# Attention pipelined one group deeper: turning and masking the probabilities a group ahead of attending

## The edit

`turn_probs(k+1)` goes ahead of `attend(k)` on PE. On DVE, `mask_turned(0)` stands before the rounds and round k masks group k+1. On ACT, `exps(k+1)` goes ahead of `copy_sinks(k)`. The turned, the masked and the sink probabilities get two buffers each; the second ones lie over banks and tiles that other steps use, so two new waits guard them (`sinks_merged`, `sinks_copied`). `merge(k+2)`, `probs_low(k+1)` and `score(k+3)` stay in their rounds.

```diff
-        own_h, prev_h = (a[:].rearrange("p a b -> p (a b)").bitcast(F16).rearrange("p (n b) -> p n b", n=8)
-                         for a in (own_p, prev_p))
-        sink_h = sb("sink_h", [8 * SINKS, P], F16)
+        sink_h = sb("sink_h", [8 * SINKS, 2, P], F16)
+        warm_rows = sb("warm_rows", [P, E], F32)
...
+        def masked_pair(even, odd):
+            return [a.bitcast(F16).rearrange("p (n b) -> p n b", n=8) for a in (even, odd[:].rearrange("p a b -> p (a b)"))]
+        own_h = masked_pair(y_pair[0][:, 1, :], own_p)
+        prev_h = masked_pair(y_pair[1][:, 1, :], prev_p)
...
-        PT_h = PT_ps[:].rearrange("p a b -> p (a b)").bitcast(F16).rearrange("p (n b) -> p n b", n=8)
+        PT_h = [a.bitcast(F16).rearrange("p (n b) -> p n b", n=8)
+                for a in (SO_ps[:, 1, :], PT_ps[:].rearrange("p a b -> p (a b)"))]
...
             def turn_probs(n):
                 gp = n % 2
                 pe.wait_ge(probs_lo, n + 1)
+                if 2 <= n < ALL - GROUPS + 2:
+                    pe.wait_ge(sinks_merged, n - 1)
                 for part in range(2):
                     for ht in range(4):
-                        pe.transpose(PT_h[:, 4 * part + ht, :], p_hl[gp][:, part, ht, :], identh[:])
+                        pe.transpose(PT_h[gp][:, 4 * part + ht, :], p_hl[gp][:, part, ht, :], identh[:])
+                if n:
+                    pe.wait_ge(sinks_copied, n)
...
-                attend(k)
                 if k + 1 < ALL:
                     turn_probs(k + 1)
+                attend(k)
...
             for k in range(ALL):
-                copy_sinks(k)
                 if k + 1 < ALL:
                     exps(k + 1)
+                copy_sinks(k)
                 if k + GROUPS < ALL:
                     copy_own(k + GROUPS)
...
-                dve.tensor_tensor(own_h, PT_h, own_t[:].unsqueeze(1).to_broadcast([P, 8, P]), ALU.mult)
-                dve.tensor_tensor(prev_h, PT_h, prev_t[:].unsqueeze(1).to_broadcast([P, 8, P]), ALU.mult).then_inc(masked, 1)
+                dve.tensor_tensor(own_h[n % 2], PT_h[n % 2], own_t[:].unsqueeze(1).to_broadcast([P, 8, P]), ALU.mult)
+                dve.tensor_tensor(prev_h[n % 2], PT_h[n % 2], prev_t[:].unsqueeze(1).to_broadcast([P, 8, P]), ALU.mult)\
+                    .then_inc(masked, 1)
...
+            mask_turned(0)
             for k in range(ALL):
                 if k:
                     normalise(k - 1)
-                mask_turned(k)
+                if k + 1 < ALL:
+                    mask_turned(k + 1)
                 if k + 2 < ALL:
                     merge(k + 2)
```

More of the change, by code:

```diff
@@ L264, in build, with SINK_ps @@
         O_ps_bank = pb("O_ps", [P, 512], F32)
-        PT_h = PT_ps[:].rearrange("p a b -> p (a b)").bitcast(F16).rearrange("p (n b) -> p n b", n=8)
+        PT_h = [a.bitcast(F16).rearrange("p (n b) -> p n b", n=8)
+                for a in (SO_ps[:, 1, :], PT_ps[:].rearrange("p a b -> p (a b)"))]
         O_ps = O_ps_bank[:, P:P + 4 * (D + 1)]
         TOP_ps, POW_ps = O_ps_bank[0:2, 0:P], O_ps_bank[:, 400:402]
-        SINK_ps = [bank[:, 404:404 + 2 * SINKS].rearrange("p (ii s) -> p ii s", ii=2) for bank in (O_ps_bank[:], SO_ps[:, 1])]
+        def SINK_ps(n):
+            banks = (O_ps_bank[:], SO_ps[:, 1] if n % 2 == 0 else PT_ps[:].rearrange("p a b -> p (a b)"))
+            return [bank[:, 404:404 + 2 * SINKS].rearrange("p (ii s) -> p ii s", ii=2) for bank in banks]
         FIRST_SINK_ps = [bank[:, 404:404 + NI * SINKS].rearrange("p (i s) -> p i s", i=NI) for bank in (O_ps_bank[:], SO_ps[:, 1])]
@@ L295, in build @@
         probs_ready, probs_turned, masked = sem("probs_ready"), sem("probs_turned"), sem("masked")
-        attended, x_ready = sem("attended"), sem("x_ready")
+        attended, x_ready, sinks_merged = sem("attended"), sem("x_ready"), sem("sinks_merged")
         dve_step, norm_step = sem("dve_step"), sem("norm_step")
@@ L569, in _ @@
                     split_lo_x(t)
-            pool.indirect_dma_start(y_pair[0][:, 1, 0:E], None, noise,
+            pool.indirect_dma_start(warm_rows[:], None, noise,
                                     bass.IndirectOffsetOnAxis(ap=part_i[:, 0:1].bitcast(U32), axis=0)).then_inc(warmed, 16)
@@ L752, in attend @@
                 if n + GROUPS < ALL:
-                    sink_products(SINK_ps, (n + GROUPS) // GROUPS, [2 * g, 2 * g + 1])
+                    sink_products(SINK_ps(n), (n + GROUPS) // GROUPS, [2 * g, 2 * g + 1])
                 for k, rows_of in enumerate((8 * SINKS, 4 * SINKS)):
-                    pe.matmul(O_ps, sink_h[0:rows_of, :],
+                    pe.matmul(O_ps, sink_h[0:rows_of, n % 2, :],
                               v_sink_hl[0:rows_of, p, k].rearrange("p a b -> p (a b)"), start=(k == 0),
@@ L768, in attend @@
                             if i:
-                                pe.matmul(o, prev_h[:, 4 * a + ht, :], v_of(b, i - 1, t), start=False, stop=False,
+                                pe.matmul(o, prev_h[n % 2][:, 4 * a + ht, :], v_of(b, i - 1, t), start=False, stop=False,
                                           skip_group_check=True)
-                            last = pe.matmul(o, own_h[:, 4 * a + ht, :], v_of(b, i, t), start=False,
+                            last = pe.matmul(o, own_h[n % 2][:, 4 * a + ht, :], v_of(b, i, t), start=False,
                                              stop=(ht == 3 and k == 2), skip_group_check=True)
@@ L1048, in copy_sinks @@
                 act.wait_ge(probs_turned, n + 1)
-                act.activation(sink_h[:], ST_ps, ACT.Copy).then_inc(sinks_copied, 1)
+                act.activation(sink_h[:, n % 2, :], ST_ps, ACT.Copy).then_inc(sinks_copied, 1)
             def split_v0():
@@ L1418, in normalise @@
                     for t in range(2):
-                        dve.tensor_tensor(comb[:, t, 2 * g:2 * g + 2, P:W], SINK_ps[t], sink_add[:, t, 2 * g:2 * g + 2, :], ALU.add)
+                        last = dve.tensor_tensor(comb[:, t, 2 * g:2 * g + 2, P:W], SINK_ps(n)[t],
+                                                 sink_add[:, t, 2 * g:2 * g + 2, :], ALU.add)
+                    last.then_inc(sinks_merged, 1)
                 dve.tensor_scalar(sums[:].rearrange("p (t ii e) -> p t ii e", t=2, e=1), o[:, :, :, D:D + 1],
```

## The program it belongs to

```python
B, H, S, D = (2, 8, 768, 64)          # n_sink, window = 4, 128
scores = (1.0 / np.sqrt(D)) * np.matmul(q, k.transpose(0, 1, 3, 2))
rel = pos[:, None] - pos[None, :]
keep = (pos[None, :] < n_sink) | ((rel >= 0) & (rel < window))
scores = np.where(keep, scores, -1000000000.0)
a = np.exp(scores - np.max(scores, axis=-1, keepdims=True))
a = a / (np.sum(a, axis=-1, keepdims=True) + 1e-09)
attn_out = np.matmul(a, v)
x = attn_out.transpose(0, 2, 1, 3).reshape(B * S, H * D)
x = _moe_ref(x=x, **moe_kwargs)       # 8 experts, top 2
return _moe2_ref(x=x, **moe2_kwargs)  # dense, d_ff 2048
```

## Where the time went without the edit

| what | value |
|---|---|
| median of 3 runs | 755.94 us |
| profiled execution | 754.76 us, its span 753.0 us |
| PE busy | 696.6 us (93%) |
| DVE busy | 504.1 us (67%) |
| ACT busy | 315.2 us (42%) |
| POOL busy | 161.4 us (21%) |
| DVE by slice of 18.8 us, first eight slices | 8 7 8 9 8 8 8 8 tenths |
| granted clock of TensorE over the span | 0.964 |

### One profiled run, no edit

How to read it: one execution, slowest core, us unless ns; L and a number is a source line. 1 busy time by engine, 2 the same in 40 slices (tenths; PEclk the granted TensorE clock), 3 DMA queues, 4 the chain that set the end, 5 groups by cost and what they waited for, 6 DMA issues and landing times.

```text
span 753.0 us, 21855 instructions
## 1 busy us (share of the span) xinstructions
PE 696.6 (93%) x7980; PEld 512.9 (68%) x7981; DVE 504.1 (67%) x941; ACT 315.2 (42%) x547; POOL 161.4 (21%) x208
## 2 busy tenths in 40 slices
PE   6988897848799999999999999889999999999998
PEld 5665665737487677766777677577757776777665
DVE  8789888898777857576685778577476733333332
ACT  3666677861442513433341544523543542221221
POOL 2468676402211011201111110332122000000000
PEclk9799997859989999999999999999999999999999
DMA  9943200735856565637465564554232100000001
GB/s 211 243 99 102 44 29 30 253 127 156 213 153 195 173 203 160 202 92 254 113 179 183 170 192 146 190 173 96 57 84 67 32 15 2 29 28 28 23 20 43
DMA packets 105905, 90.48 MB, mean 120 GB/s; under 512 B 79616, under 2 KB 79616, under 8 KB 105856
## 3 DMA queue, kind: packets, MB, share of 16 engines
q1 hardware_dynamic: 57776, 59.51, 25.6%
q10 hardware_dynamic: 43888, 16.67, 9.7%
q0 software_dynamic: 4192, 13.64, 6.3%
HBM read 65.16 MB, written 15.47 MB: 107 GB/s over the span
## 4 chain that ended last, share of the span: by engine, by line
PE 60%; DVE 17%; issue 7%; ACT 6%; SPq 3%; DMA 2%; ACTq 2%; POOL 2%; DVEq 2%; POOLq 0%
PE SO_ps L876 5%; PE SO_ps L877 5%; PE SO_ps L878 5%; PE S_ps L876 4%; PE S_ps L878 4%; PE O_ps L893 4%; PE S_ps L877 4%; PE O_ps L892 4%; PE O_ps L891 4%; PE PT_ps L891 4%; PE PT_ps L893 4%; PE PT_ps L892 4%; DVE w_abs L1435 3%; SPq L447 2%; ACT w_ring L1062 2%
## 5 line engine op out<-in xcount | busy, mean ns | idle before, releaser
L876 PE MATMUL SO_ps<-xT,w_ring 128*128 128x128 f16 x832 | 143.2, 221 | 9.8 <-issue 4.8
L876 PE MATMUL S_ps<-xT,w_ring 128*128 128x128 f16 x832 | 140.8, 219 | 4.6 <-ACT xT L1162 1.3
L877 PE MATMUL SO_ps<-xT,w_ring 128*128 128x128 f16 x832 | 143.1, 221 | 0.0
L878 PE MATMUL SO_ps<-xT,w_ring 128*128 128x128 f16 x832 | 143.1, 221 | 0.0
L878 PE MATMUL S_ps<-xT,w_ring 128*128 128x128 f16 x832 | 140.8, 219 | 0.0
L877 PE MATMUL S_ps<-xT,w_ring 128*128 128x128 f16 x832 | 140.8, 219 | 0.0
L1062 ACT ACTIVATE w_ring<-stages,w_scale 128x1024 f32 (+1 forms) x80 | 85.7, 1137 | 82.3 <-DVE w_scale L1455 47.7
L1470 DVE SCALAR_TENSOR_TENSOR w_ring<-stages,w_scale,w_ring 128x1024 f32 (+1 forms) x80 | 97.7, 1280 | 26.3 <-ACT w_ring L1062 23.0
L876 PEld LDWEIGHTS SO_ps<-xT,w_ring 128*128 128x128 f16 x832 | 82.3, 99 | 15.6 <-issue 11.7
L876 PEld LDWEIGHTS S_ps<-xT,w_ring 128*128 128x128 f16 x832 | 81.4, 98 | 8.9 <-issue 5.4
L877 PEld LDWEIGHTS SO_ps<-xT,w_ring 128*128 128x128 f16 x832 | 82.3, 99 | 1.6
(11 more groups left out here) (343 smaller groups left out, 1217.3 us busy)
## 6 DMA issues: line engine op xcount, KB each, us to landing
stages<-in_moe_w SPq DMA_DIRECT2D x14, 2048.0 KB, 9.1
y_sorted<-y_sb ACTq DMA_DIRECT2D x28, 256.0 KB
stages<-in_moe_w SPq DMA_DIRECT2D x8, 512.0 KB, 3.5
stages<-in_moe_w_in SPq DMA_DIRECT2D x2, 2048.0 KB, 8.1
stages<-in_moe_w_out SPq DMA_DIRECT2D x2, 2048.0 KB, 9.1
x2T<-in_q SPq DMA_DIRECT2D x16, 192.0 KB, 3.3
x2T<-in_k SPq DMA_DIRECT2D x16, 192.0 KB, 3.8
stages<-in_v SPq DMA_DIRECT2D x16, 192.0 KB, 3.8
```

The source lines that it names most:

```text
L876: pe.matmul(h, w_hi_c, xT[parity][:, c, :], start=(c == 0), stop=False)
L877: pe.matmul(h, w_hi_c, xT[parity][:, DC + c, :], start=False, stop=False)
L878: last = pe.matmul(h, w1_v2[:, ring, 1, c, f * P:(f + 1) * P], xT[parity][:, c, :], start=False, stop=(c == DC - 1))
```

## Expected

Bound: a loop through DVE, ACT, POOL and PE, 7.0 us per group. 27 + 22 x 7.0 = 181 us for the last mask against 139.5, less about 1 us afterwards: 755.9 + 41 = 797 us, range 784 to 809.

## Timing with the edit

The edit cost 7.7% of the run time.

The changed kernel took 812.69 us (median of 4 runs, 811.69 to 814.4). Beside the kernel before on the same chips the ratio is 1.0775, interval 1.0726 to 1.0824: 7.7% slower. The forecast was 797 us, 784 to 809. Now and then an execution of the kernel before falls into a second, slower state (764 to 773 us at a lower granted clock); all ratios here leave such runs out, so they need not equal the quotient of the medians.

A forecast was written before the change was run, and what follows sets the result against it.

The forecast's parts named there:

- the turning: PE's transposing of a group's probabilities, one term of the loop, taken as 0.77 us from one group of the kernel before.
- the second mask: DVE's mask of group 1, where the 22 turns start: about 2 us earlier than before, at some 27 us.
- what follows the last mask: The stretch after attention's last mask: keeps its length, less about 1 us for the attending already done.
- The ring and its length: Loop from mask and merge through ACT, POOL and PE to the next mask: 7.0 us per group, 22 turns.
- What lies beside the ring: DVE's normalising and odd jobs in attention: hidden in the 4.4 us that DVE is idle each turn.
- a lower clock: A PE that idles more may get a lower clock, making it longer; named without a size.
- The rival named in the prediction: Merges run ahead of masks after all; group sheds about 0.5 us, some 744 us; within 2%: 0.03, faster: 0.02.

## Afterwards

### Why the prediction had the direction and the mechanism, and missed the size

**The main cause.** The change removed the round of slack between a group's merge and its mask (the masking of its turned, that is transposed, probabilities). On DVE the mask of group k+1 stands ahead of the merge of group k+2, and the very next mask needs what that merge sets off. So mask, merge, exponentials, low half and turning form a ring, run through once per group, and 22 turns of 5.02 us became 22 turns of 7.32 us: 50.6 of the 59.7 us between the two profiles. Exchanging merge and mask in the DVE round of the changed kernel, and nothing else, opened the ring: 763.9 us instead of 812.7 us. Closing such a ring in the kernel before, by one round's delay of the merge, made that kernel 11.0% slower without any part of the change (836.9 us); that ring is longer, since PE attends in it ahead of the turning.

**The steps that failed.** Three terms of the prediction's sum were sized too small, and together they put the time outside the range: the turning, taken at 0.77 us in every turn, cost 6.1 us more over the 22 turns; the second mask, set at 27 us, came 4.4 us later; and what follows the last mask, said to keep its length less 1 us, was 7.8 us longer than that. Each is taken up below.

**The ring and its length: right.** The prediction added 2.65 us on DVE, 2.04 us on ACT, 1.33 us on POOL, 0.77 us of turning and four or five handoffs of 0.05 us to 7.0 us, from one group of the kernel before. At PE's full clock the ring takes 7.04 us. Durations read from a trace in which the chain was hidden held when it became the limit.

**What lies beside the ring: right.** Normalising and the odd jobs of DVE fitted into its idle time. So did a wait that the change made on PE, 12.5 us in all for the copies of the sinks: copying them ahead of the exponentials again left the time at 813.4 us.

**The clock of the turning: the term that was sized too small.** The turning was taken at 0.77 us in every turn. It took about 1.25 us in 13 of the 22 turns, the eight large transposes 1.03 us instead of 0.62. Windows on two turnings of neighbouring turns in the kernel after, start:end and length first, then the busy times of PE, its weight loads, DVE, ACT and POOL with their instructions, then the granted clock:

```profile
51.71:52.49 0.78, 0.78 (x10) 0.61 (x10) 0.00 (x0) 0.09 (x1) 0.78 (x1) 1.00 0.00 0
58.75:60.01 1.26, 1.26 (x10) 0.95 (x10) 0.00 (x0) 0.61 (x2) 1.19 (x2) 0.50 0.00 0
```

The clock was 1.00 in all nine short turnings and 0.50 in all long ones but one (1.21 us at 0.90). Over all 22 turns the granted clock was 0.63, over the same stretch before 0.90. The Trainium skill says in "TensorE: Matmul & The Clock Gate", Part 1, that the array runs at 1.2 GHz or at 2.4 GHz and that activity releases the throttle; the granted clocks of 1.00 and 0.50 in the turnings agree with these two levels. The same matmuls are spread over 161.0 us instead of 110.4, and the clock fell with it. What the clock cost inside the ring is 13 x 0.47 = 6.1 us: the prediction's term of 0.77 us a turn was on average some 0.28 us too small. The prediction named a lower clock in words and gave it no term in its sum, although the kernel before already had turnings of 1.03 us with 0.29 us behind them (its first one, at 21.9 us).

**The start of the ring: 4.4 us late, nearly all from where the diff's new tile moved other arrays.** The second mask was forecast at 27 us and came at 31.4. The new tile of 32 bytes shifted the arrays behind it, the loads of the values took 4.7 instead of 3.8 us to land, and the first mask moved from 23.2 to 25.8 us. With that tile padded to 256 bytes the changed kernel's first two masks came at 23.4 and 27.2 us, and it took 809.9 us. An unused tile of 32 bytes in the kernel before moved its first mask to 25.8 us and made it 0.6% slower (interval 0.2 to 1.0%).

**Behind the last mask: forecast 1 us shorter, measured 6.8 us longer.** 2.7 us of it lie between the last mask and the matmul that ranks the tokens (18.5 us before, 21.2 after). Most of that is DVE work which the change put behind the last mask. With the mask a round ahead, a copy for the gate, a split of x and the normalising of group 22 follow the last mask; before, they preceded it. The kernel before, then the kernel after, from the second half of the last mask to the copy that comes next in both:

```profile
140.10 0.68 DVE L1404 TENSOR_TENSOR prev_p<-PT_ps,prev_t 128x1024 f16<-128x1024 f16 x1
140.69 0.68 DVE L1519 COPY h_lo<-S_ps 128x1024 f16<-128x1024 f16 x1
```

```profile
193.02 0.68 DVE L1422 TENSOR_TENSOR prev_p<-PT_ps,prev_t 128x1024 f16<-128x1024 f16 x1
193.62 0.68 DVE L1540 COPY h_hi<-S_ps 128x1024 f16<-128x1024 f16 x1
194.22 0.74 DVE L1545 SCALAR_TENSOR_TENSOR x<-x_sb,small,x 128x512 f16<-128x512 f32 x1
...
195.34 0.43 DVE L1448 TENSOR_TENSOR x_sb<-O_ps,rsums 128x256 f32<-128x256 f32 x1
195.76 0.69 DVE L1540 COPY h_lo<-S_ps 128x1024 f16<-128x1024 f16 x1
```

That is 2.1 us, from 193.62 to 195.76. With merge and mask exchanged, where the ring is open, the same work stands there and the stretch is 20.6 us; with the 32-byte shift alone it is 18.6 us. In the kernel before with its merge one round later it is 20.5 us for another reason, waits of DVE for PE that are 2.0 us longer than before. So the prediction's "less about 1 us for the attending already done" left out the DVE work that stays behind. The other 4.1 us come behind that matmul, in the experts and the dense network (595.0 us before, 599.1 after), and their cause stays open: the other kernels have 594.0 us (the shift alone) to 600.2 us (the sinks copied first), and no run separated this from what varies between runs.

**The sum.** By profiles the forecast was 753.0 + 41 = 794 us, 19 us below the 812.7 measured: 4.4 us of late start, 7.0 us in the ring (6.1 of it the clock), 7.8 us behind it. By the medians the miss is 812.7 - 797 = 15.7 us. The range of 784 to 809 us had no room for three terms that all erred to the short side. The rival named in the prediction, a misread order of the rounds with 744 us, did not occur.

**What a deeper pipeline could have brought.** With the ring open, the changed kernel took 5.25 us per turn against 5.02 before and stayed 1.3% slower than the kernel before (0.8 to 1.8%); the shifted arrays, which it still has, cost the kernel before 0.6% by themselves. In some turns DVE worked without a pause, as in one of 4.66 us from mask to mask, but before 13 masks it still waited for the turning, 15.2 us in all. DVE was busy 98.4 of 110.4 us in the turns before, so, by an estimate that leaves its work as it is, the waits that a deeper pipeline could remove were at most some 12 us.

### What to carry to other kernels

Before moving a stage ahead by one round, write down for each engine the order of one round and follow the item that comes last: if an engine consumes item n+1 and only then starts item n+2, while its next round needs n+2, the whole chain between is paid once per round. Deepening one stage must take the stages that feed it along, or at least put the producer's start ahead of the wait on that engine; here that order alone was worth 49 us. Price a ring by the sum of its durations, take the share of it on PE at both clock levels, and look at where a new tile moves the arrays that large loads write.

### What the runs showed of the hardware that was not expected

- The place of an array within 64 (or 256) bytes changed the rate of loads into it. The values come in rows of 256 bytes (20,897 of 20,899 packets of the first 22 us were under 512 B). An offset of 32 bytes in the destination lowered the rate from between 253 and 288 GB/s to between 196 and 218 GB/s while the values load, in the kernel before. The changed kernel had 214 to 219 GB/s there, and 259 to 286 GB/s with the new tile padded. Whether 64 or 256 bytes is the unit was not tried. The array for the queries and keys lies 32 bytes behind a multiple of 64 in the built programs of the kernel before, the kernel after and these two; moving it was not tried. The Trainium skill has a rule of this kind in "DMA: Bandwidth & Descriptors", How a descriptor splits into AXI transactions, for descriptors that do not start at a multiple of 256 bytes, in words of reading; no run here shows that the same split is at work.
- The granted clock changed from one turn to the next in a steady ring, with the same instructions but for the odd jobs: 1.00 in turnings of 0.78 us and 0.50 in turnings of about 1.25 us, with PE busy 130.8 of the 161.0 us.
